# Retention start: first tile and its decays loaded whole, second tile's queries decayed in two halves, third tile's decays made early

**Profile.** One profiled execution on the slowest core, in us unless ns is written; L12 is line 12 of the kernel. 1 busy time (PEld: TensorE's weight loads), 2 busy tenths in 40 slices (PEclk: granted clock), 3 DMA queues, 4 the chain that ended last, 5 costly groups with the idle time before them and its releaser, 6 DMA issues.

```text
span 657.7 us, 10674 instructions
## 1 busy us (share of the span) xinstructions
PE 647.8 (98%) x4092; PEld 568.2 (86%) x4092; DVE 437.1 (66%) x682; ACT 267.8 (41%) x502; POOL 302.9 (46%) x229
## 2 busy tenths in 40 slices
PE   7999999999989999999999999999999999999998
PEld 5888888888878888999999999989999999999996
DVE  6779785184184178048777777777777777777777
ACT  2353576266265256134434333343343333333331
POOL 3568157547377226315644544356445432222232
PEclk9999999999999999999999999999999999999999
DMA  8997404672774607043444444744444458454412
GB/s 329 406 406 266 129 0 177 240 267 113 289 286 146 275 1 288 0 176 145 199 185 176 177 176 177 264 184 176 176 184 194 201 183 318 196 203 200 178 65 96
DMA packets 31009, 129.03 MB, mean 196 GB/s; under 512 B 2800, under 2 KB 12272, under 8 KB 22768
## 3 DMA queue, kind: packets, MB, share of 16 engines
q1 hardware_dynamic: 30528, 128.01, 50.2%
q10 hardware_dynamic: 432, 0.36, 0.2%
HBM read 100.57 MB, written 27.79 MB: 195 GB/s over the span
## 4 chain that ended last, share of the span: by engine, by line
PE 89%; POOL 4%; DMA 3%; DVE 1%; ACT 1%; issue 1%; SPq 0%; ACTq 0%; POOLq 0%
PE psum L1165 30%; PE psum L1141 26%; PE psum L1054 13%; PE psum L1085 12%; PE psum L1028 2%; PE psum L992 2%; PE psum L1067 2%; DMA o_by_pair<-outs 1%; POOL win L475 1%; DMA qk<-qk 1%; POOL pieces L505 1%; PE psum L1022 1%; DMA outs_raw<-w_out 1%; POOL qk L471 1%; PE psum L1006 1%
## 5 line engine op out<-in xcount | busy, mean ns | idle before, releaser
L546 POOL TENSOR_TENSOR gs<-gate,gs 128x384 fp32r<-128x384 f32 x96 | 117.5, 1225 | 222.9 <-ACT gs L722 222.9
L1165 PE MATMUL psum<-o_ring,gs 128*128 128x512 f32 (+1 forms) x870 | 200.7, 389 | 0.0
L1165 PEld LDWEIGHTS psum<-o_ring,gs 128*128 128x128 f32 x870 | 162.2, 188 | 32.9 <-DVE acc L937 0.3
L1141 PE MATMUL psum<-toks,w_ring 128*128 128x384 f32 x1008 | 179.6, 335 | 0.2 <-ACT kept L699 0.2
L1141 PEld LDWEIGHTS psum<-toks,w_ring 128*128 128x128 f32 x1008 | 175.7, 188 | 2.6 <-ACT kept L699 0.5
L1054 PE MATMUL psum<-win,xs 128*128 128x512 f32 x432 | 103.2, 394 | 1.7 <-DVE xs L798 1.7
L722 ACT ACTIVATE gs<-gate 128x384 fp32r<-128x384 f32 x96 | 50.4, 525 | 127.9 <-DVE gate L919 127.9
L907 DVE TENSOR_TENSOR sums<-psum,kept 128x384 f32<-128x384 f32 x72 | 40.1, 558 | 84.9 <-PE psum L1141 84.7
L1054 PEld LDWEIGHTS psum<-win,xs 128*128 128x128 f32 x432 | 79.9, 188 | 18.0 <-DVE xs L798 2.0
L919 DVE SCALAR_TENSOR_TENSOR gate<-sums,gate 128x384 f32<-128x384 f32 x72 | 88.2, 1224 | 2.5
L1085 PE MATMUL psum<-lnT,wout 128*128 128x512 f32 x384 | 88.3, 390 | 0.0
(11 more groups left out here) (80 smaller groups left out, 608.7 us busy)
## 6 DMA issues: line engine op xcount, KB each, us to landing
w_ring<-w_by_pair SPq DMA_DIRECT2D x24, 1792.0 KB, 8.9
o_ring<-o_by_pair SPq DMA_DIRECT2D x24, 1024.0 KB, 4.8
w_by_pair<-pieces SPq DMA_DIRECT2D x8, 1792.0 KB, 8.2
kv<-kv SPq DMA_DIRECT2D x16, 512.0 KB, 14.4
o_by_pair<-outs SPq DMA_DIRECT2D x8, 1024.0 KB, 10.3
qk<-qk SPq DMA_DIRECT2D x15, 512.0 KB, 14.4
out<-acc SPq DMA_DIRECT2D x17, 256.0 KB, 6.6
outs_raw<-w_out SPq DMA_DIRECT2D x8, 512.0 KB, 6.1
```

Source lines behind the costliest of these rows:

```text
L546: pool.tensor_tensor(gs[i % 2][q][:, 1, :], gate[:, n % 2], gs[i % 2][q][:, 0, :].bitcast(F32), ALU.subtract).then_inc(gate_lo, 1)
L1141: last = pe.matmul(bank, w_ring[j][:, w, a, k, :], toks[g % 2][:, t, b, k, :], start=(first and k == 0 and (w, t) == (0, 0)), stop=(last_o ...
L1165: last = pe.matmul(ps_o[(m + part) % 4][:, to], gs[j][q][:, x, cols], o_ring[j][:, w, c, to], start=(c == 0 and (x, w) == (0, 0)), stop=(c ...
```

**Starting point.**

| what | value |
|---|---|
| time, median of 3 runs | 659.9 us (659.72 to 661.82) |
| profiled execution | 659.57 us, span 657.7 us |
| PE busy | 647.8 us (98%) |
| DVE, POOL, ACT busy | 437.1, 302.9, 267.8 us |
| granted TensorE clock | 1.0 |
| DMA rate in slices 1 to 4 of 40 | 329, 406, 406, 266 GB/s |
| chain that ended last | PE 89%, POOL 4%, DMA 3% |

**Computes.**

```
B, H, S, D = 4, 8, 576, 64
gamma = 1.0 - 2.0 ** (-5.0 - arange(H))
Dmat = where(rel >= 0, gamma ** rel, 0)          # rel = query position - key position
x = ((q @ k.T) / sqrt(D) * Dmat) @ v             # retention, per batch and head
x = x as 2304 tokens of 512
h = x @ w_in (512 x 1024); e = exp(h - max(h)); solu = h * e / sum(e)
x = layernorm(solu) * g_ln @ w_out (1024 x 512)
h = x @ w_in2 (512 x 2048); g = where(h >= 1, h, where(h <= -1, 0, (h + 1)**2 / 4))
out = g @ w_out2 (2048 x 512)
```

**Patch.** The first tile's queries and keys come by one DMA in place of two, and so do its decays; GpSimd still multiplies them in two halves. The second tile's queries are now multiplied in two halves too, and TensorE starts its scores after the first. VectorE makes the decays of tiles 1 and 2 before it does anything else (before: tile 1 alone), and from then on runs one step further ahead.

```diff
--- before.py
+++ after.py
@@ -208,7 +208,6 @@
         kv_in = [sem(f"kv_in{j}") for j in range(TILE_SLOTS)]
         qk_tail_in = [sem(f"qk_tail_in{j}") for j in range(2)]
         tail_in = [sem(f"tail_in{j}") for j in range(2)]
-        first_in, first_dec = sem("first_in"), sem("first_dec")
         raw_in = [sem(f"raw_in{j}") for j in range(2)]
         win_in = [sem(f"win_in{k}") for k in range(KM)]
         wout_in = [sem(f"wout_in{i}") for i in range(K1 // 2)]
@@ -270,7 +269,10 @@
 
         def q_made(b, t):
 
-            return step(b, t) + 2
+            return step(b, t) + 1 + min(step(b, t) + 1, 2)
+
+        def halves(b, t):
+            return 2 if step(b, t) < 2 else 1
 
         def v_made(b, t):
 
@@ -356,15 +358,10 @@
                 sp.dma_start(wout_raw[:, 2 * i:2 * i + 2, :], w_out[2 * i * P:2 * (i + 1) * P, :].rearrange(
                     "(o p) n -> p o n", o=2)).then_inc(wout_in[i], 16)
 
-            first = qk[0, :, 0:2 * PAIRS * P].rearrange("p (a c q) -> p a c q", a=2, c=PAIRS)
-            sp.dma_start(qk_slots[0][:, :, 0:2, :], first[:, :, 0:2, :]).then_inc(first_in, 16)
-            sp.dma_start(qk_slots[0][:, :, 2:4, :], first[:, :, 2:4, :]).then_inc(qk_in[0], 16)
-            load_kv(0, 0)
             for b in range(2):
                 for t in range(FULL):
-                    if (b, t) != (0, 0):
-                        load_qk(b, t)
-                        load_kv(b, t)
+                    load_qk(b, t)
+                    load_kv(b, t)
                 load_qk(b, FULL)
                 if b == 0:
                     load_tail_values(0)
@@ -455,20 +452,17 @@
             def decayed(b, t):
                 t0, nq = SEQ_TILES[t]
                 q = qk_of(b, t)[:, 0].rearrange("p c q -> p (c q)")
-                if (b, t) == (0, 0):
-                    half = 2 * nq
-                    pool.wait_ge(first_dec, 16)
-                    pool.wait_ge(first_in, 16)
-                    pool.tensor_tensor(q[:, 0:half], q[:, 0:half], qdec[:, 0:half], ALU.mult).then_inc(q_ready, 1)
-                    pool.wait_ge(qdec_in, 16)
-                    pool.wait_ge(qk_in[0], 16)
-                    pool.tensor_tensor(q[:, half:2 * half], q[:, half:2 * half], qdec[:, half:2 * half],
+                if b == 0:
+                    if t:
+                        pool.wait_ge(qdec_made, t)
+                    else:
+                        pool.wait_ge(qdec_in, 16)
+                pool.wait_ge(*qk_landed(b, t))
+                d0, width = PAIRS * t0, PAIRS * nq // halves(b, t)
+                for part in range(halves(b, t)):
+                    cols = slice(part * width, (part + 1) * width)
+                    pool.tensor_tensor(q[:, cols], q[:, cols], qdec[:, d0 + part * width:d0 + (part + 1) * width],
                                        ALU.mult).then_inc(q_ready, 1)
-                    return
-                if b == 0:
-                    pool.wait_ge(qdec_made, t)
-                pool.wait_ge(*qk_landed(b, t))
-                pool.tensor_tensor(q, q, qdec[:, PAIRS * t0:PAIRS * (t0 + nq)], ALU.mult).then_inc(q_ready, 1)
 
             def lo_win(k):
                 pool.wait_ge(win_hi, k + 1)
@@ -553,9 +547,7 @@
 
         @block.scalar
         def _(act):
-            half = 2 * P
-            act.dma_start(qdec[:, 0:half], q_decay[:, 0:half]).then_inc(first_dec, 16)
-            act.dma_start(qdec[:, half:2 * half], q_decay[:, half:2 * half]).then_inc(qdec_in, 16)
+            act.dma_start(qdec[:, 0:PAIRS * P], q_decay).then_inc(qdec_in, 16)
             act.dma_start(tables[:], const_tables).then_inc(tables_in, 16)
 
 
@@ -799,9 +791,9 @@
                                          ALU.mult, ALU.subtract).then_inc(x_lo, 1)
 
             dve.wait_ge(tables_in, 16)
-            dve.wait_ge(first_dec, 16)
             dve.wait_ge(qdec_in, 16)
             decay_of(1)
+            decay_of(2)
             decayed_values(0, 0)
             for b in range(BATCH):
                 for t in range(NT):
@@ -810,8 +802,8 @@
                     mask_scores(b, t)
                     if step(b, t) + 1 < STEPS:
                         decayed_values(*divmod(step(b, t) + 1, NT))
-                    if b == 0 and t + 2 < NT:
-                        decay_of(t + 2)
+                    if b == 0 and t + 3 < NT:
+                        decay_of(t + 3)
             lo_x(1)
             for k in range(K1 - 2):
                 lo_wout(k)
@@ -975,19 +967,14 @@
             def scores(b, t):
                 _, nq = SEQ_TILES[t]
                 i = step(b, t)
-                if i == 0:
-                    pe.wait_ge(q_ready, 1)
-                    pe.wait_ge(first_in, 16)
-                else:
-                    pe.wait_ge(q_ready, q_made(b, t))
-                    pe.wait_ge(*qk_landed(b, t))
+                pe.wait_ge(q_ready, q_made(b, t) - halves(b, t) + 1)
+                pe.wait_ge(*qk_landed(b, t))
                 if i >= 1:
 
                     pe.wait_ge(masked, 2 * i - 1)
                 for p in range(PAIRS):
-                    if i == 0 and p == 2:
-                        pe.wait_ge(q_ready, 2)
-                        pe.wait_ge(qk_in[0], 16)
+                    if halves(b, t) == 2 and p == 2:
+                        pe.wait_ge(q_ready, q_made(b, t))
                     for h in range(2):
                         last = pe.matmul(scores_at(i, h)[rows_at(b, t), p * nq:(p + 1) * nq], qk_of(b, t)[rows_of(h), 1, p, :],
                                          qk_of(b, t)[rows_of(h), 0, p, :], start=True, stop=True, skip_group_check=True)
```

**Outcome.** Change in run time: -0.18%.

The changed kernel takes 659.48 us in the median of 22 runs (658.16 to 660.48), the kernel before 660.0 us in 22 runs beside it (659.08 to 662.35). The ratio is 0.9982, with a 95% interval of 0.9973 to 0.999: about half a microsecond by the medians, 1.2 us by the ratio. The forecast was 659.5 us.

What follows compares the result with a forecast made beforehand. TensorE, 98% busy, was taken to bound the kernel, so what counts is how much sooner the second tile's scores start. A gain of 0.2 to 0.7 us gave 659.9 - 0.4 = 659.5 us, range 658.6 to 660.5.

Steps and rivals of the forecast that it cites:

- One issue less ahead of the tables may add 0.45 us: At the start, one issue less ahead of the tables (about 0.45 us) may add as much to the 0.3 us gained.
- a little more if the load lands earlier: Second tile's load: landing earlier, with one issue ahead of it gone, adds a little to the queries' 0.55 us.
- The extra multiply moves the values and the mask back by 0.6 us: VectorE's start: the third tile's decays move the values and the mask back by one multiply, about 0.6 us.
- the forecast 0.2 to 0.7: Second tile's scores: they start 0.2 to 0.7 us sooner, 0.3 us with the tables landing as before.
- The next mask starts later, but in time to keep TensorE fed: After the second scores: the next mask starts later than before, yet in time to keep TensorE fed; no size given.
- The halves let TensorE start 0.55 us sooner: Second tile's queries: a half costs 0.72 us, so the queries alone let TensorE start about 0.55 us sooner.
- Later the gain should pass through: Rest of the kernel: the gain should pass; loads have about 1 us of slack, one wait of 0.40 us is left.

Runs made afterwards that it cites:

- the first comparison: The changed kernel against the kernel before, 22 runs of each: 659.48 us against 660.0 us, ratio 0.9982.
- the second (3 and 9): The changed kernel run again with no edit beside the kernel before on another occasion, 12 runs: 659.45 us, ratio 0.9982.

**Why the time came out as forecast, and why the reasons did not.**

**The main cause.** The measured gain is small (ratio 0.9982, about 0.5 us by the medians) because it is the difference of two larger effects. Loading the first tile and its decays whole is worth 2.6 us: that alone, put into the kernel before, took 657.35 us against 659.94 us, ratio 0.9951 (0.9933 to 0.997). Making the later tiles' decays early takes most of it back, 1.8 us: the change without that part took 657.62 us, with it 659.45 us on the same chip. The halves of the second tile's queries are worth nothing that can be measured: the change without the early decays differs from the whole loads alone by just these halves, and took 657.62 us against 657.35.

So the forecast of 659.5 us, a gain of 0.4 us, was right in its number partly by luck: it had a small gain less a small cost, where the runs show a gain of over 2 us less a cost of nearly 2 us. Both were taken too small, and the two errors cancelled.

**One issue less ahead of the tables may add 0.45 us: the term that was mis-sized.** The forecast gave the whole loads less than half a microsecond. For the tables that was near: they were issued 0.50 us sooner, and VectorE began 0.64 us sooner (7.08 us for 7.72). What was missed is the second tile. The forecast had "a little more if the load lands earlier" for it; it was issued 0.60 us sooner and was there 1.2 us sooner (it ended GpSimd's wait at 8.15 us in place of 9.33). With loads alone both the second and the third scores start over 1.0 us sooner (9.57 for 10.66, 12.19 for 13.24). Between two traces of the kernel before such marks differ by up to 0.24 us.

The tile whole is not enough: with its decays still in two, the tables took 6.9 us to land in place of 6.0, VectorE began at 8.60 us, and no gain could be told (0.9992, 0.9982 to 1.0001), although 2.65 MB had moved in the first 9 us, as in the changed kernel, for 2.30 MB before. The decays whole by themselves were not tried, so whether both loads have to be whole is open. The Trainium skill, DMA: Bandwidth & Descriptors, section "Issuing engines are not separate DMA queues", says that DMAs of all issuing engines run on the same 16 engines and interleave; the later tables, on ScalarE's queue, when only a load of SyncE's queue was changed, agree with it.

**What the forecast did not have at all: TensorE's clock at the start.** In about half of the kernel before's executions (11 of 23 on one chip, 14 of 20 on another) the mean granted clock is below 0.998, and on the first chip those take 661.45 us against 659.48 us. With whole loads and decays in their old place it was 0 of 12 executions. So of the 2.6 us of the whole loads about 0.5 us is the rarer lower clock (659.94 us over all executions of the kernel before, 659.48 us at the full clock). One profile, of the change with the fourth tile's decays made later, caught such a fall: TensorE idle for 1.99 us until 9.7 us, and then the granted clock at 0.50 (the 1.2 GHz level) to 12.8 us. The Trainium skill, TensorE: Matmul & The Clock Gate, section "What's actually happening", says that the clock is gated by recent activity between two levels, 1.2 and 2.4 GHz; the 0.50 of that trace agrees.

What decides on the fall is not shown. TensorE's wait for the first values was 0.4 and 0.6 us in the two kernels that never had the lower clock. But it was 1.4 and 2.4 us in two traces of the kernel before, 2.1 and 1.5 us in two of the changed kernel, and 1.6 us with the first tile alone whole, all five at the full clock, while the lower clock came in 11 of 34 executions of the changed kernel and in 11 of 12 with the tile alone whole. So the length of the gap does not order the counts, and it was not varied by itself. Nor does a lower clock always cost 2 us: the changed kernel took 659.53 us with it and 659.43 us without in the first comparison (8 and 14 executions), and 659.83 and 659.17 us in the second (3 and 9). Its advantage over the kernel before at the full clock is only 0.3 us (659.17 for 659.48).

**The extra multiply moves the values and the mask back by 0.6 us: right in kind, too small.** Between the change without the early decays and the whole change, the end of the values moves from 8.42 to 9.52 us, by 1.10. Only 0.6 of it is the extra multiply. The rest is a collision: the values' multiply now starts at 8.31 us, just after GpSimd began on the second tile's queries at 8.17, and takes 1.21 us in place of 0.68. That moves the second scores by 1.10 us too (9.18 to 10.28). They still start 0.38 us before those of the kernel before, inside the forecast 0.2 to 0.7, only because the loads gave more than was thought.

**The next mask starts later, but in time to keep TensorE fed: wrong.** The third scores wait 0.82 us for the second mask and start at 13.75 us, 0.5 us later than before (13.24). In both kernels VectorE makes one tile's decays just ahead of that mask. In the changed one GpSimd was in its multiply for the third tile at that moment (10.72 to 12.45 us), so the decays took 1.76 us in place of 0.69. The kernel before had no such collision there, for a reason that the forecast did not see: the decays in that place were the third tile's own, and GpSimd *waited* for them (1.27 us, until 11.88 us), so the two engines took turns. Made early, they set GpSimd free to run beside VectorE, and the two stood in each other's way. With the decays of the fourth tile and the tail a step later the ratio was 0.9963 (0.9946 to 0.9981), and at the full clock it took 658.26 us against the changed kernel's 659.17, on another chip and with intervals that overlap: this share of the cost is likely and not certain.

The Trainium skill, SBUF — State Buffer, section "Who interferes with whom", states that a VectorE instruction with two inputs in SBUF contends with a GpSimd instruction that reads SBUF, and calls the contention an exclusive lock. The traces agree: both slowed multiplies read two SBUF tiles (0.69 became 1.76 us, 0.68 became 1.21), while the mask, which reads its scores from PSUM, kept its 1.28 us beside GpSimd's work. The kernel before has it too, later on, so it is not peculiar to the new loads. There a multiply of the values beside GpSimd's weight piece takes 2.88 us:

```profile
45.59 2.36 POOL L475 TENSOR_TENSOR win<-win_raw,win 128x1024 fp32r<-128x1024 f32 x1
...
45.61 2.88 DVE L774 TENSOR_TENSOR kv<-kv,tables 128x512 f32<-128x512 f32 x1
```

**The halves let TensorE start 0.55 us sooner: 0.39 us, and lost.** The second scores came 0.39 us sooner with halves than without (9.18 for 9.57), but the third then waited 0.31 us for GpSimd's multiply, which itself waits for decays that VectorE makes in its own order (12.26 for 12.19). A start that the next step does not need is given back.

**Later the gain should pass through: not shown, and not one for one.** In eight traces (two each of the kernel before and the changed kernel, one each of the four variants) the span is, within 0.15 us, the start of the first feed-forward matmul, plus a later wait of TensorE near 186 us, plus 589.1 us. Before it is 66.85 + 1.74 + 589.1, after 67.82 + 0.74 + 589.1, both 657.7. The wait hangs on a chain that ends in a store and a load of weights, and these took 14.7 us before and 13.5 us after. A start that was 0.5 us late had become 0.97 us by then, with a gap of 0.92 us on TensorE at 52.65 us, where the kernel before had one of 0.40 us at 54.84. And with the whole loads alone a start that was 1.05 us ahead had shrunk to 0.05 us by then (66.80 + 0.92 + 589.1, a span of 656.7 us as traced). So in the traces the whole loads shorten the span by the wait near 186 us and not by the start, and a profile whose span is the same says nothing about the start; only the rows of the start do.

**What stays open.** That the whole loads gain and the early decays cost is shown by running the parts; by what path a microsecond at 10 us reaches the end at 657 us is not. The weights' store takes 8.53 us in both traces of the kernel before and 7.8 us in the six others, which all load the first tile whole; why was not tried. Loads alone gained 2.1 us between executions at the full clock (657.35 against 659.48), but its profiled execution was the slowest of its six (658.54, the fastest 656.99), so no trace shows the quicker ones.

**What to carry to other kernels.**

At a cold start, first ask when the small table lands that an engine waits for. Here one load fewer ahead of it and one whole load in place of two halves were worth more than finer pieces that start sooner, and more bytes in the first microseconds were worth nothing while that table came late. Before moving work to an "earlier, free" place on VectorE, look at what GpSimd does at that moment: a dependency that made the two take turns may have been what kept them quick. And when a change of several parts moves the time little, run the parts alone; here one was worth 2.6 us, one cost 1.8, and one did nothing.

**What the runs showed of the hardware that was not expected.**

- VectorE's multiply of 128x512 with both inputs in SBUF took 1.76 us in place of 0.69 beside a GpSimd multiply, and GpSimd's, which ran beside that one and the values' multiply before it, took 1.73 in place of 1.27.
- Executions of one program come with two mean granted clocks. In the kernel before those at 0.994 to 0.997 took 661.45 us in the median, the others 659.48 us; in the changed kernel the difference was 0.1 and 0.7 us. The one trace taken at 0.997, of a variant, has a single stretch of half clock in its start, from about 9.7 to past 12.8 us.
- A load of 94 KB took 6.9 us to land when another queue's loads were made of longer packets while its own queue kept two short loads ahead of it, and 5.9 to 6.2 us in the seven other traces.
